# A gated linear attention before two mixing layers: output and state matmuls cut into tiles of 64 stationary columns

## What was changed

The outputs of a chunk are computed for its first and its last 64 tokens by matmuls of their own, each with 64 stationary columns, writing partitions 0 to 63 and 64 to 127 of the output bank in turn. The growth of the state is computed for each head by itself (64 stationary columns, 48 streamed) where one matmul did two heads (128 and 96); the blocks between different heads, which nothing reads, are no longer computed. The last chunk of a batch grows no state, and its keys are no longer transposed back or copied.

```diff
@@ -591,8 +591,8 @@
                     act.wait_ge(act_ln, C * a + c + 1)
                     act.activation(keep[:, c % 3, :, :], keep[:, c % 3, :, :], ACT.Exp, scale=-1.0
                                    ).then_inc(act_p, 1)
-                elif kind == "A":
-                    act.wait_ge(pe_kb, C * a + c + 1)
+                elif kind == "A" and c < C - 1:
+                    act.wait_ge(pe_kb, NST * a + c + 1)
                     act.activation(kback[:, :, :], pairs(bank_kb), ACT.Copy).then_inc(act_kb, 1)
                 elif kind == "y":
                     act.wait_ge(pe_y, C * a + c + 1)
@@ -1007,12 +1007,13 @@
                                                ident[:, :])
                         ins.then_inc(pe_r, 1)
                 elif kind == "A":
-                    if begun or c > 0:
-                        pe.wait_ge(act_kb, n)
                     pe.wait_ge(dve_r, r_done(a, "k", c))
-                    for p in range(NP):
-                        ins = pe.transpose(bank_kb[:, p * P:(p + 1) * P], kd[:, slot, p, :], ident[:, :])
-                    ins.then_inc(pe_kb, 1)
+                    if c < C - 1:
+                        if begun or c > 0:
+                            pe.wait_ge(act_kb, NST * a + c)
+                        for p in range(NP):
+                            ins = pe.transpose(bank_kb[:, p * P:(p + 1) * P], kd[:, slot, p, :], ident[:, :])
+                        ins.then_inc(pe_kb, 1)
 
                     to = [ring("scores0"), ring("scores1")]
                     for p in range(NP):
@@ -1032,20 +1033,28 @@
                     elif begun:
                         pe.wait_ge(dve_s, NST * a)
                     for p in range(NP):
+
                         if c > 0:
-                            pe.matmul(bank_y[:, 2 * D * p:2 * D * (p + 1)], qd[:, slot, p, :], state[:, p, :],
-                                      start=True, stop=False)
+                            for t in range(2):
+                                toks = slice(64 * t, 64 * t + 64)
+                                pe.matmul(bank_y[toks, 2 * D * p:2 * D * (p + 1)], qd[:, slot, p, toks],
+                                          state[:, p, :], start=True, stop=False)
                         for j in range(2):
                             h = 2 * p + j
-                            ins = pe.matmul(bank_y[:, D * h:D * (h + 1)], scores[:, j, p, :],
-                                            v_in[:, c % 3, h, :], start=(c == 0), stop=(c == 0 or j == 1))
+                            for t in range(2):
+                                toks = slice(64 * t, 64 * t + 64)
+                                ins = pe.matmul(bank_y[toks, D * h:D * (h + 1)], scores[:, j, p, toks],
+                                                v_in[:, c % 3, h, :], start=(c == 0), stop=(c == 0 or j == 1))
                     ins.then_inc(pe_y, 1)
                     if c < C - 1:
-                        pe.wait_ge(act_kb, n + 1)
+                        pe.wait_ge(act_kb, NST * a + c + 1)
+
                         for p in range(NP):
-                            ins = pe.matmul(bank_s[:, 2 * D * p:2 * D * (p + 1)], kback[:, p, :],
-                                            v_in[:, c % 3, 2 * p:2 * p + 2, :].rearrange("p h d -> p (h d)"),
-                                            start=True, stop=True)
+                            for j in range(2):
+                                h = 2 * p + j
+                                ins = pe.matmul(bank_s[64 * j:64 * j + 64, D * h:D * (h + 1)],
+                                                kback[:, p, 64 * j:64 * j + 64], v_in[:, c % 3, h, :],
+                                                start=True, stop=True)
                         ins.then_inc(pe_s, 1)
 
             def lead(a, step):
```

## What the kernel has to compute

```python
def _attn_ref(q, k, v, f_logit):            # B, H, S, D = 4, 8, 768, 48
    f = 1.0 / (1.0 + np.exp(-f_logit))
    for t in range(S):
        state = f[:, :, t, :, None] * state + np.einsum('bhd,bhe->bhde', k[:, :, t], v[:, :, t])
        y[:, :, t] = np.einsum('bhd,bhde->bhe', q[:, :, t], state)

def _moe_ref(x, U, V, w_ch1, w_ch2):        # rank 32, 384 -> 1536 -> 384
    xt = x.transpose(0, 2, 1)
    u = x + (xt @ U @ V).transpose(0, 2, 1)
    return u + np.maximum(u @ w_ch1, 0.0) @ w_ch2

def _moe2_ref(x, w_theta, w_tok_r, w_tok_i, w_ch):
    theta = x @ w_theta
    yr = np.einsum('ts,bsd->btd', w_tok_r, x * np.cos(theta))
    yi = np.einsum('ts,bsd->btd', w_tok_i, x * np.sin(theta))
    u = x + yr + yi
    return u + np.maximum(u @ w_ch, 0.0)
```

## Baseline

| | |
|---|---|
| median of 3 runs | 809.31 us (805.67 to 810.76) |
| the profiled execution | 809.83 us, its span 808.2 us |
| TensorE matmul (PE) busy | 761.2 us, 94% of the span |
| TensorE weight load (PEld) busy | 733.9 us, 91% |
| VectorE (DVE), ScalarE (ACT) busy | 404.4 us (50%), 292.3 us (36%) |
| chain that ended last | PE 86%, DVE 6% |
| L1040, outputs from scores | 53.8 us busy in 384 passes, 268 ns one |
| L1036, outputs from the state | 33.4 us in 160 passes, 291 ns |
| L1046, growth of the state | 21.9 us in 160 passes, 280 ns |
| L1021, scores | 28.8 us in 384 passes, 291 ns |
| L1014, keys transposed back | 15.1 us in 96 passes, 281 ns |

### Profiler output for the unedited kernel

How to read it: one execution, slowest core, us unless ns; L and a number is a source line. 1 busy time by engine, 2 the same in 40 slices (tenths; PEclk the granted TensorE clock), 3 DMA queues, 4 the chain that set the end, 5 groups by cost and what they waited for, 6 DMA issues and landing times.

```text
span 808.2 us, 13338 instructions
## 1 busy us (share of the span) xinstructions
PE 761.2 (94%) x4937; PEld 733.9 (91%) x4937; DVE 404.4 (50%) x767; ACT 292.3 (36%) x473; POOL 124.8 (15%) x99
## 2 busy tenths in 40 slices
PE   3767789999999999999999999998999999999998
PEld 2456689999999999999999999997999999999998
DVE  3778256475246465247466241256436436437414
ACT  5645135444125444125354121236333333332321
POOL 0463000000000000000000000002542342342330
PEclk9879899999999999999999999999899999999999
DMA  9994504232014332013310018003101301301201
GB/s 168 229 271 64 74 17 76 63 69 51 11 31 67 71 68 50 11 32 59 79 40 1 11 40 312 19 11 113 35 20 40 117 19 39 117 19 39 79 1 59
DMA packets 123730, 54.42 MB, mean 67 GB/s; under 512 B 104000, under 2 KB 121664, under 8 KB 123680
## 3 DMA queue, kind: packets, MB, share of 16 engines
q1 hardware_dynamic: 120224, 48.97, 27.9%
q10 hardware_dynamic: 3456, 4.72, 1.7%
HBM read 44.24 MB, written 9.44 MB: 66 GB/s over the span
## 4 chain that ended last, share of the span: by engine, by line
PE 86%; DVE 6%; DMA 2%; ACT 2%; issue 2%; SPq 1%; POOLq 0%; DVEq 0%; ACTq 0%
PE bank L978 21%; PE bank L980 21%; PE bank L979 21%; PE bank L1040 5%; PE bank L1021 3%; DMA gate_raw<-in_f_logit_dram 2%; PE bank L1036 2%; PE bank L1005 2%; PE bank L1059 2%; PE bank L1046 2%; PE bank L1134 2%; PE bank L1014 1%; PE bank L1068 1%; PE bank L996 1%; DVE decay L747 1%
## 5 line engine op out<-in xcount | busy, mean ns | idle before, releaser
L548 POOL TENSOR_TENSOR zf<-xa,sincos 128x384 f32<-128x384 f32 x48 | 49.2, 1047 | 599.1 <-PE bank L980 489.2
L978 PE MATMUL bank<-uth,w1h 128*128 128x384 f32 x288 | 101.1, 351 | 2.9 <-DVE x_out L828 1.7
L978 PE MATMUL bank<-w2h,hh 128*128 128x384 f32 x288 | 101.3, 352 | 0.0
L978 PE MATMUL bank<-zh,wth 128*128 128x384 f32 x288 | 100.2, 348 | 0.0
L980 PE MATMUL bank<-zh,wtl 128*128 128x384 f32 x288 | 97.3, 338 | 0.0
L980 PE MATMUL bank<-uth,w1l 128*128 128x384 f32 x288 | 97.2, 338 | 0.0
L979 PE MATMUL bank<-zl,wth 128*128 128x384 f32 x288 | 97.1, 337 | 0.0
L979 PE MATMUL bank<-utl,w1h 128*128 128x384 f32 x288 | 97.0, 337 | 0.0
L980 PE MATMUL bank<-w2h,hl 128*128 128x384 f32 x288 | 96.7, 336 | 0.0
L979 PE MATMUL bank<-w2l,hh 128*128 128x384 f32 x288 | 96.5, 335 | 0.0
L619 ACT ACTIVATE hh<-bank 128x384 fp32r<-128x384 f32 x96 | 46.9, 488 | 130.6 <-PE bank L980 130.4
(11 more groups left out here) (119 smaller groups left out, 1389.9 us busy)
## 6 DMA issues: line engine op xcount, KB each, us to landing
f_in<-in_f_logit_dram SPq DMA_DIRECT2D x24, 192.0 KB, 3.7
q_in<-in_q_dram SPq DMA_DIRECT2D x24, 192.0 KB, 3.3
k_in<-in_k_dram SPq DMA_DIRECT2D x24, 192.0 KB, 4.0
v_in<-in_v_dram SPq DMA_DIRECT2D x24, 192.0 KB, 3.6
gate_raw<-in_f_logit_dram SPq DMA_DIRECT2D x4, 1152.0 KB, 11.4
w_raw<-in_moe_w_ch_dram SPq DMA_DIRECT2D x6, 768.0 KB, 6.3
x_spill<-x_out ACTq DMA_DIRECT2D x24, 192.0 KB, 1.9
xa<-x_spill SPq DMA_DIRECT2D x24, 192.0 KB, 3.0
```

Source lines behind the costliest of these rows:

```text
L548: ins = pool.tensor_tensor(zf[:, k % 2, i, :], xa[:, k % C, :], sincos[k % 2][:, i, :], ALU.mult)
L978: pe.matmul(out_ap, wh, xh, start=start, stop=False)
```

## On the chip

The edit saved 3.2% of the run time.

The changed kernel takes 783.66 us (782.62 to 784.73, four runs) against 810.03 us of the kernel before in the same comparison (805.67 to 813.12, four runs): a ratio of 0.9679, 95% interval 0.9646 to 0.9712. The profiled execution took 782.62 us, its span is 781.0 us.

A forecast was written before the change was run, and what follows sets the result against it. TensorE was taken to bound the loop over the batches. From 809 us, narrow passes take 22, shape changes add 7 and key transposes take 2: about 793, stated as 795 us, range 780 to 816.

The forecast's parts named there:

- Where it acts: Loop over the batches: TensorE is busy 109.76 of 110 us, so a change in its stream's length moves the end.
- What a pass costs: Outputs and state growth: a full pass takes 0.11 us with 48 or 96 columns, so the weight load sets it.
- a narrow pass: Outputs and state growth: 0.037 us each, saving 6.5 us in each of three loop batches, about 3 in the first.
- What the change of shape costs: Around each chunk's outputs: switching tile shape costs about 0.3 us for each of 24, 7 us in all.
- The keys: Last chunk of each batch: four key transposes go, 0.44 us each time, under 2 us in all.
- The other side: Load and matmul pairs issue no faster than about 0.06 us; it ends at 818 us; slower by over 1%: 0.10.
- The first batch's attention: Ahead of the loop: TensorE has slack (23.27 of 30 us), so narrow passes save only about 3 us.

## Looking back

### Why the prediction was right, and which terms were mis-sized

**The main cause.** The kernel went from 810.03 to 783.66 us because matmuls with 64 stationary columns in the left and in the right half of TensorE overlap when they are issued in turn. With the very same passes, tiles and loads, but all of the left ones ahead of all of the right ones, the kernel took 816.94 us, longer than before the change. In turn a pass took 0.0275 us (48 streamed columns) or 0.045 (96); within one side by itself 0.055 and 0.09 us, twice as long. The stretch from the large layer's first matmul to that of the token mixing, which holds the loop over the batches, took 443.5 us in turn and 467.8 with one side after the other, at granted clock 0.99 in both. Narrow passes by themselves (0.055 us against 0.10 with 48 columns) only make up for there being twice as many; the gain is the overlap.

**Where it acts.** The prediction said that TensorE sets the time in the loop over the batches, and that what shortens its stream there moves the end. So it was: the stretch with the loop went from 463.4 to 443.5 us with TensorE busy for 98% of both, and the other engines' busy time there fell by less than 2 us.

**What a pass costs.** The prediction put a full pass at 0.11 us whether it streams 48 or 96 columns, and concluded that the weight load alone sets it. The average is right, the reading is not: the rows that it used give 0.10 us (4 passes of 48 columns in 0.41) and 0.13 or 0.12 (2 of 96 in 0.26, 8 in 0.93), and narrow passes within one side take 0.055 and 0.09, so the streamed columns count as well.

For a narrow pass it estimated 0.037 us, from the scores, which ran at 0.068 with tiles of 64 rows in turn and full 128-column loads. The direction and the mechanism (two tiles overlap) were right; the term was mis-sized. The 48 passes of a chunk's outputs and the 16 of its state growth take 4 x (0.18 + 0.22) + 0.47 = 2.07 us without the shape change, so 0.032 us a pass. In place of 6.5 us a batch the narrow passes save 5 x (3.61 - 2.07) = 7.7 in the chunks with a state, and about 0.8 in the first chunk, whose 32 passes of 48 columns take about 0.9 us where 16 took 1.72. One reason is that the 0.068 held the change of shape too: the trace has the scores' passes 0.055 us apart (six of them from 197.49 to 197.82 us), 0.88 of the 1.09 us for 16. The other may be that these stream 128 columns where the narrow ones stream 48 and 96; no run separates this from the width of the load.

**What the change of shape costs.** It was put at 0.3 us for each chunk's outputs, 7 us in all, from the 0.37 us of the full matmul behind the scores. Measured within the kernel after: 0.14 us ahead and 0.19 behind, 24 x 0.33 = 7.9 us; against the kernel before it is 0.38 us for a chunk with outputs and growth (1.16 us gained where the passes alone give 1.54). This term was good. That it is real and is paid for each visit to a shape, however short, was shown with the state's growth alone cut into narrow tiles: of the 0.93 us of each growth 0.46 were saved and 0.30 given back, and the kernel took 806.83 us, ratio 0.9976 (0.9944 to 1.0008). With the outputs alone it took 793.01 us. The parts do not add up for the same reason: outputs, state growth and the last chunk's keys alone shorten the stretch with the loop by 12.4, 2.4 and 0.7 us, 15.5 together, and the whole change by 19.8. In the whole change outputs and state growth share one visit, and the seam between them, which cost 0.13 us with the outputs alone (growth 1.06 us and not 0.93) and 0.13 with the growth alone (0.60 and not 0.47), is gone from 15 steps: 3.9 us, 19.4 by this sum. The clock at the start of the stretch makes each of these differences uncertain by about 1 us.

**Parallel tiles and the drain.** "TensorEngine Tiling (Array Packing)" of the Trainium skill says under Key Properties that different tiles can execute weight loads and matmuls in parallel, and that changing the tiling mode drains the engine. Both agree with this case's traces: the factor of two between in turn and not in turn, and the 0.14 and 0.19 us at the two edges; that these are a drain is the skill's word for them, the traces show only the time.

**The keys.** The transposes of each last chunk were expected to give under 2 us. Left out alone, they took 0.7 us from the stretch with the loop, where 3 x 0.44 = 1.3 were expected; the granted clock at its start was lower than before (0.68 against 0.80 over 8 us), so that this difference can't size the term.

**The other side.** The prediction's way to slower, that a load and a matmul can't follow the last ones sooner than in about 0.06 us, is ruled out: they follow each other in 0.0275 us on average across the two tiles. In a single tile a pass of 48 columns does take 0.055 us, and with all of one side ahead of the other the kernel did end there, at 816.94 us where that way had 818.

**The sum.** 795 us was said, and 783.66 measured, 11 less and near the low end of the range of 780 to 816. The prediction's own terms give 809 - 22 + 7 - 2 = 792, and not the 793 and then 795 that it says; and 352 passes at 0.037 us are 13.0 us a batch and not 13.5. In the loop its terms come to 3 x (6.5 - 1.8 + 0.44) = 15.4 us, and 19.8 were measured: the passes gave 6 us more and the changes of shape took some of it back. The first batch's attention was put at 3 - 1.8 + 0.44 = 1.6 us and gave 3.6 in the trace, although at a lower granted clock (0.84 against 0.90). The prediction read this batch's slack off the stretch from 80 to 110 us, but the batch ends near 90 us there and the leading steps and the start of the loop follow. The leading steps (the low-rank product ahead of the large layer), put at nothing, ran 2.9 us shorter at a granted clock of 0.93 where the kernel before had 0.76. That part is not the shorter stream: with only the last chunk's keys left out the same steps took 10.24 us too, at clock 0.92, against 13.08. How much of it stands in the medians is open, since only one execution of each kernel has a trace.

**What stays open.** The runs do not tell what sets the 0.055 us of a 48-column pass within one tile. The full tile took 0.10 us with the same 48 columns, which fits the load. But 48 streamed columns more cost 0.01 to 0.03 us in the full tile and 0.035 in the narrow one, with loads of the same width, so the load is not all of it. No run with other widths was made.

### What to carry to other kernels

In this kernel splitting small fp32 matmuls into two column tiles paid only with left and right alternating in the order of issue; the same split, one side after the other, took 816.94 us against 810.34 without a split. Try the alternating order first. Count the changes of tile shape, 0.3 to 0.4 us a visit here, and put all work of one shape side by side: the state's growth, cut alone, shortened the loop by 2.4 us, and beside the outputs it and the keys gave 7.5 (451.0 to 443.5). When two traces are compared, check the granted clock in stretches that the change doesn't touch before their difference is put down to it.

### What the runs showed of the hardware that was not expected

- One narrow tile by itself needs 0.09 us for a pass of 96 streamed columns and 0.055 for one of 48. With the two tiles in turn the cost per pass is half, 0.045 and 0.0275 us. Every fp32 matmul is two passes in the same tile, so the order of issue is two passes left, two passes right; but the starts do not come by twos of one tile. Passes of the state's growth at work in short windows of the kernel after (the number behind x):

```profile
183.43:183.44 0.01, 0.01 (x2) 1.00 0.84 173
183.44:183.45 0.01, 0.01 (x4) 1.00 1.01 211
183.50:183.51 0.01, 0.01 (x6) 1.00 1.41 288
```

  They start in pairs, some 0.06 us apart. With one side after the other a tile's own passes start about 0.05 us apart (85.47, 85.52, 85.58 us in the left-then-right run), so I take each pair to be a left and a right one; the trace does not name the tile.
- Where one side's run of passes ended and the other's began, starts of the two lines mix in the trace (85.42, 85.43, 85.47, 85.52 us, from the run with one side after the other): passes of the left tile that stand later in the program start while the right tile still has some to start.
- In the kernel before, 24 passes of the low-rank product took 7.10 us, at a granted clock of 0.57; with only the last chunk's keys left out the same 24 took 4.11 us, at 1.00: a 3 us difference that looks like an effect of a change and needs none.
